# First x in 1 KB pieces, four chunks of w1 in buffers of their own: the start-up of an attention and mixture-of-experts kernel

### What is the reference?

```python
scores = x @ state.T / 8                 # per batch and head
xread = softmax(scores) @ state          # 512 rows
sread = softmax(scores.T) @ x            # 32 rows
t = concat([xread, sread])               # 544 rows x (8 heads x 64) per batch, 2304 x 512 in all
# first mixture: all 8 experts for every row
P = exp(t @ w_gate - max); 8 rounds of dividing by row sums, then by column sums, times N/E
u = sum_e P[:, e] * (relu(t @ w1[e]) @ w2[e])          # w1: 512 x 1024, w2: 1024 x 512
# second mixture: each row goes to one expert
out = gate * sigmoid(u @ w_output_gate)[e] * (relu(u @ r_w1[e]) @ r_w2[e]), e = argmax(u @ r_gate)
```

### What does the change do?

The first batch of x is loaded in four pieces by pairs of heads (`load_first_x`): piece c is heads 2c and 2c + 1, with 4 tokens of 64 values, 1 KB, in one run. It lands in x_first, which lies on slot 1 of x_in, and four copies (`order_x`, pieces 0 and 2 on VectorE, 1 and 3 on ScalarE) put it into slot 2 in the order that the old loads gave. TensorE turns piece c when it is copied. ScalarE's queue now takes pieces 1 and 3 and w1(1) and w1(3), SP's takes state, pieces 0 and 2, w1(0), w1(2), then w2(0), w2(1), w1(4), w2(2) and the rest in a new order. Chunks 2 and 3 of w1 get high and low buffers of their own (w1_more, in the place of w2l of chunks 4 to 7), and chunk 3 a raw one (w1raw_more, in that of slot 3 of w2raw), so loads of w2(3) and the split of w2 chunks 4 to 7 get waits for them. Splits of w1 stand earlier in ScalarE's list, those of chunks 4, 5 and 6 earlier in VectorE's; the split of state into stTh moves from ScalarE to VectorE; the turn of the scores stands ahead of the product of chunk 0; POOL loads x of batch 1 once one chunk of w1 is split.

```diff
@@ -132,6 +132,11 @@
         stT_bd, _ = place("stT_bd", [P, PAIRS, 2 * NS], F32, acc_at + 4 * 4 * J * D)
         lgT, _ = place("lgT", [2 * E, N], F32, xT_at)
         st_in, _ = place("st_in", [P, B * G, 2, DH], F32, h_at)
+        x_first, _ = place("x_first", [P, H, J * DH], F32, acc_at + 4 * J * D)
+        w1_more, _ = place("w1_more", [P, 2, 2, BANK], F32R, w2_at + 4 * CF * D + 4 * 4 * D)
+        w1raw_more, _ = place("w1raw_more", [P, BANK], F32, h_at + 4 * 4 * BANK + 4 * 3 * D)
         first_out, _ = place("first_out", [P, OUT_RING, BANK], F32, acc_at + 4 * J * D)
         a1, _ = place("a1", [P, J * H * NS], F32, sT_at)
         a2, _ = place("a2", [P, G, BANK], F32, sT_at + 4 * CF * P)
@@ -205,7 +210,8 @@
         PS = ctx.enter_context(nc.psum_tensor("PS", [P, 8, BANK], F32))
         x_loaded = [sem(f"x_loaded{b}") for b in range(B)]
-        x0_loaded = [sem(f"x0_loaded{j}") for j in range(J)]
+        x0_loaded, x0_copied = [sem(f"x0_loaded{c}") for c in range(CD)], [sem(f"x0_copied{c}") for c in range(CD)]
+        w1_more_loaded = sem("w1_more_loaded")
         zeroed = sem("zeroed")
         state_loaded, gates_loaded = sem("state_loaded"), sem("gates_loaded")
         pool_made = sem("pool_made")
@@ -273,6 +279,21 @@
                 return s_step, m - 2 * CD + 1
             return sw_done, 2 * (m - 2 * CD) + 2
+        def w1_parts(m):
+            if m in (2, 3):
+                return w1_more[:, m - 2, 0, :], w1_more[:, m - 2, 1, :]
+            return w1h[:, m % 2, :], w1l[:, m % 2, :]
+        def w1_raw(m):
+            return w1raw_more[:, :] if m == 3 else w1raw[:, m % W1_RING, :]
+        def w1_here(m):
+            if m == 3:
+                return w1_more_loaded, 16
+            return w1_loaded[m % W1_RING], 16 * (m // W1_RING + (0 if m % W1_RING == 0 and m else 1))
         def chunks_at(i):
             e, ls = i // XS, i % XS
@@ -337,20 +358,25 @@
             src = x[b].rearrange("h (p j) d -> j p h d", j=J)[j]
             queue.dma_start(x_in[:, (b + 2) % 3, j, :].rearrange("p (h d) -> p h d", h=H), src).then_inc(
-                x_loaded[b] if b else x0_loaded[j], 16)
+                x_loaded[b], 16)
+        def load_first_x(queue, c):
+            src = x[0, 2 * c:2 * c + 2].rearrange("h (p j) d -> p h (j d)", j=J)
+            queue.dma_start(x_first[:, 2 * c:2 * c + 2, :], src).then_inc(x0_loaded[c], 16)
         @block.sync
         def _(sp):
             def load_w1(m):
                 e, half, c = chunk_of(m)
-                if m >= W1_RING:
+                if m > W1_RING:
                     sp.wait_ge(w1_lo, m - W1_RING + 1)
-                sp.dma_start(w1raw[:, m % W1_RING, :], w1[e, c * P:(c + 1) * P, half * BANK:(half + 1) * BANK]).then_inc(
-                    w1_loaded[m % W1_RING], 16)
+                sp.dma_start(w1_raw(m), w1[e, c * P:(c + 1) * P, half * BANK:(half + 1) * BANK]).then_inc(w1_here(m)[0], 16)
             def load_w2(k):
                 if k >= W2_RING:
                     sp.wait_ge(w2_ready, k - W2_RING + 1)
+                if k == 3:
+                    sp.wait_ge(w1_lo, CD)
                 e, fc = k // CF, k % CF
                 sp.dma_start(w2raw[:, k % W2_RING, :], w2[e, fc * P:(fc + 1) * P, :]).then_inc(w2_loaded[k % W2_RING], 16)
@@ -394,24 +420,24 @@
                     sp.dma_start(swraw[u * NS:(u + 1) * NS, q % SW_RING, :, :], src[u]).then_inc(sw_loaded[q % SW_RING], 16)
             sp.dma_start(st_in[:, :, 0, :], state.rearrange("b (g r) n d -> (r n) (b g) d", r=4)).then_inc(state_loaded, 16)
-            load_x_rows(sp, 0, 0)
-            load_x_rows(sp, 0, 1)
-            load_w1(1)
-            load_w1(3)
+            load_first_x(sp, 0)
+            load_first_x(sp, 2)
+            load_w1(0)
+            load_w1(2)
+            load_w2(0)
+            load_w2(1)
+            load_w1(4)
+            load_w2(2)
             direct_sw(0)
-            load_w2(0)
-            load_w1(4)
+            load_w1(5)
             direct_sw(1)
             direct_sw(2)
-            load_w2(1)
             direct_sw(3)
-            load_w1(5)
+            load_w1(6)
+            load_w2(3)
             for k in range(CD):
                 store_sw(k)
-            load_w1(6)
             load_w1(7)
-            load_w2(2)
-            load_w2(3)
             for k in (CD, CD + 1):
                 direct_sw(k)
                 store_sw(k)
@@ -481,7 +507,7 @@
             step(pool.affine_select(out=ident[:, :], in_=ident[:, :], compare_op=ALU.not_equal, fill=1.0,
                                     base=0, pattern=[[-1, P]], channel_multiplier=1))
-            pool.wait_ge(w1_hi, 3)
+            pool.wait_ge(w1_hi, 1)
             for j in range(J):
                 load_x_rows(pool, 1, j)
             pool.wait_ge(sw_first, 16 * OUT_RING)
@@ -623,12 +649,13 @@
             def states_w1(m, bank):
                 _, _, c = chunk_of(m)
-                for hi, lo in ((stTh, w1h), (stTh, w1l), (stTl, w1h)):
+                w_hi, w_lo = w1_parts(m)
+                for k, (st, w) in enumerate(((stTh, w_hi), (stTh, w_lo), (stTl, w_hi))):
                     for u in range(2):
                         rows = slice(u * 64, (u + 1) * 64)
-                        last = mm(PS[:, bank + u, :], hi[rows, c, :, :].rearrange("p b n -> p (b n)"), lo[rows, m % 2, :],
-                                  start=(lo is w1h and hi is stTh), stop=(hi is stTl))
-                        if hi is stTl:
+                        last = mm(PS[:, bank + u, :], st[rows, c, :, :].rearrange("p b n -> p (b n)"), w[rows, :],
+                                  start=(k == 0), stop=(k == 2))
+                        if k == 2:
                             last.then_inc(sw_done, 1)
             def rows_w1(m, bank):
@@ -668,21 +695,18 @@
                     last = tr(PS[:, 4 + k // 4, (k % 4) * P:(k % 4 + 1) * P],
                               st_in[:, k, :, :].rearrange("p u d -> p (u d)"), ident[:, :])
                 last.then_inc(stT_done, 1)
-                for j in range(J):
-                    pe.wait_ge(x0_loaded[j], 16)
-                    for c in range(CD):
-                        last = tr(PS[:, c, j * P:(j + 1) * P], x_in[:, 2, j, c * P:(c + 1) * P], ident[:, :])
-                        if j == J - 1:
-                            last.then_inc(xT_done, 1)
+                for c in range(CD):
+                    pe.wait_ge(x0_copied[c], 1)
+                    x_turn(0, c, c)
                 pe.wait_ge(stT_ready, 2)
                 pe.wait_ge(xT_ready, 4)
                 states_scores(0, 0, 4)
                 states_scores(0, 1, 5)
-                pe.wait_ge(st_lo, 2)
-                states_chunk(0, 6)
                 pe.wait_ge(s2_ready, 2)
                 scores_turn(0, 0, 0)
                 scores_turn(0, 1, 1)
+                pe.wait_ge(st_lo, 2)
+                states_chunk(0, 6)
                 states_chunk(1, 2)
                 pe.wait_ge(sw_out[0], 1)
                 pe.wait_ge(sw_out[1], 1)
@@ -1073,11 +1097,11 @@
         def _(act):
             A = nc.scalar.activation
-            load_x_rows(act, 0, 2)
-            load_x_rows(act, 0, 3)
-            for m in (0, 2):
+            load_first_x(act, 1)
+            load_first_x(act, 3)
+            for m in (1, 3):
                 e, half, c = chunk_of(m)
-                act.dma_start(w1raw[:, m, :], w1[e, c * P:(c + 1) * P, half * BANK:(half + 1) * BANK]).then_inc(w1_loaded[m], 16)
+                act.dma_start(w1_raw(m), w1[e, c * P:(c + 1) * P, half * BANK:(half + 1) * BANK]).then_inc(w1_here(m)[0], 16)
             def copy_x(b, c, bank):
                 act.wait_ge(xT_done, CD * b + c + 1)
@@ -1128,10 +1152,18 @@
                 A(lgT[:, i * S:i * S + n], PS[0:2 * E, bank, 0:n], ACT.Copy).then_inc(lgT_ready, 1)
             def high_w1(m):
-                act.wait_ge(w1_loaded[m % W1_RING], 16 * (m // W1_RING + 1))
-                if m >= 2:
+                act.wait_ge(*w1_here(m))
+                if m in (4, 5):
+                    act.wait_ge(*chunk_used(m - 4))
+                elif m >= 6:
                     act.wait_ge(*chunk_used(m - 2))
-                A(w1h[:, m % 2, :], w1raw[:, m % W1_RING, :], ACT.Copy).then_inc(w1_hi, 1)
+                A(w1_parts(m)[0], w1_raw(m), ACT.Copy).then_inc(w1_hi, 1)
+            def order_x(c):
+                act.wait_ge(x0_loaded[c], 16)
+                A(x_in[:, 2, :, c * P:(c + 1) * P].rearrange("p j (h d) -> p h j d", h=2),
+                  x_first[:, 2 * c:2 * c + 2, :].rearrange("p h (j d) -> p h j d", j=J), ACT.Copy).then_inc(x0_copied[c], 1)
             def high_w2(k):
                 act.wait_ge(w2_loaded[k % W2_RING], 16 * (k // W2_RING + 1))
@@ -1177,6 +1209,7 @@
             def attention_first():
                 act.wait_ge(pool_made, MADE_FIRST)
                 A(att_small[:, 120:121], ident[:, 0:1], ACT.Copy)
+                order_x(1)
                 act.wait_ge(zeroed, 1)
```

(57 more changed lines are left out.)

### Where does the old version spend its time?

How to read it: one execution, slowest core, us unless ns; L and a number is a source line. 1 busy time by engine, 2 the same in 40 slices (tenths; PEclk the granted TensorE clock), 3 DMA queues, 4 the chain that set the end, 5 groups by cost and what they waited for, 6 DMA issues and landing times.

```text
span 1609.4 us, 20505 instructions
## 1 busy us (share of the span) xinstructions
PE 1554.0 (97%) x7280; PEld 1254.0 (78%) x7281; DVE 632.9 (39%) x1013; ACT 516.6 (32%) x875; POOL 59.3 (4%) x81
## 2 busy tenths in 40 slices
PE   4999999999999999999999999999999986999996
PEld 3788868878877887788778878877888875888885
DVE  4464564335333433333343334333422235545221
ACT  4443352234223313322332233233312232534121
POOL 1000000000000000000000000000000001111110
PEclk8999999999999999999999999999999987999998
DMA  7710153134123403331242124122300233433110
GB/s 209 203 34 18 55 182 93 53 99 130 33 79 95 128 14 105 106 98 33 88 132 70 53 84 140 39 79 75 103 26 27 92 131 131 164 132 138 39 46 11
DMA packets 100340, 143.57 MB, mean 89 GB/s; under 512 B 20704, under 2 KB 53472, under 8 KB 100256
## 3 DMA queue, kind: packets, MB, share of 16 engines
q1 hardware_dynamic: 93728, 128.55, 25.1%
q0 software_dynamic: 4160, 12.85, 2.7%
q10 hardware_dynamic: 2368, 1.05, 0.3%
HBM read 98.88 MB, written 43.25 MB: 88 GB/s over the span
## 4 chain that ended last, share of the span: by engine, by line
PE 94%; DVE 2%; DMA 1%; ACT 1%; issue 1%; SPq 0%; ACTq 0%; POOL 0%; DVEq 0%; POOLq 0%
PE PS L859 15%; PE PS L860 14%; PE PS L861 14%; PE PS L845 7%; PE PS L847 7%; PE PS L846 7%; PE PS L629 3%; PE PS L1009 2%; PE PS L1032 2%; PE PS L1011 2%; PE PS L1033 2%; PE PS L1010 2%; PE PS L1034 2%; PE PS L1019 1%; PE PS L899 1%; PE PS L619 1%
## 5 line engine op out<-in xcount | busy, mean ns | idle before, releaser
L859 PE MATMUL PS<-w2h,hTh 128*128 128x512 f32 x1024 | 408.6, 399 | 0.0
L1496 DVE SCALAR_TENSOR_TENSOR hTl<-PS,hTh 128x512 fp32r<-128x512 f32 x256 | 177.0, 692 | 575.6 <-ACT hTh L1163 575.5
L860 PE MATMUL PS<-w2l,hTh 128*128 128x512 f32 x1024 | 399.7, 390 | 0.0
L861 PE MATMUL PS<-w2h,hTl 128*128 128x512 f32 x1024 | 399.4, 390 | 0.0
L1163 ACT ACTIVATE hTh<-PS 128x512 fp32r<-128x512 f32 x256 | 153.0, 598 | 673.8 <-PE PS L847 673.8
L859 PEld LDWEIGHTS PS<-w2h,hTh 128*128 128x128 f32 x1024 | 192.6, 188 | 58.6 <-DVE hTl L1496 18.9
L861 PEld LDWEIGHTS PS<-w2h,hTl 128*128 128x128 f32 x1024 | 192.5, 188 | 41.2
L860 PEld LDWEIGHTS PS<-w2l,hTh 128*128 128x128 f32 x1024 | 192.9, 188 | 37.3
L845 PE MATMUL PS<-aTh,swh 128*128 128x512 f32 x512 | 202.0, 395 | 7.8 <-DVE swl L1492 6.8
L846 PE MATMUL PS<-aTl,swh 128*128 128x512 f32 x512 | 200.1, 391 | 0.0
L847 PE MATMUL PS<-aTh,swl 128*128 128x512 f32 x512 | 200.1, 391 | 0.0
(11 more groups left out here) (227 smaller groups left out, 1584.6 us busy)
## 6 DMA issues: line engine op xcount, KB each, us to landing
sw_rows<-swout SPq DMA_DIRECT2D x124, 256.0 KB, 2.4
swraw<-sw_rows SPq DMA_DIRECT2D x496, 64.0 KB, 2.3
raw<-in_moe_w SPq DMA_DIRECT2D x10, 2048.0 KB, 8.6
w1raw<-in_moe_w SPq DMA_DIRECT2D x70, 256.0 KB, 3.3
w2raw<-in_moe_w SPq DMA_DIRECT2D x64, 256.0 KB, 2.7
x_rows<-acc SPq DMA_DIRECT2D x16, 256.0 KB, 2.8
x_in<-in_x POOLq DMA_DIRECT2D x12, 256.0 KB, 5.5
sw_rows<-first_out SPq DMA_DIRECT2D x4, 256.0 KB, 5.6
```

The source lines that it names most:

```text
L859: mm(PS[:, 4 + j, :], hTh[:, i % 2, ts], w2h[:, fc, :], start=(fc == 0), stop=False)
L860: mm(PS[:, 4 + j, :], hTh[:, i % 2, ts], w2l[:, fc, :], start=False, stop=False)
L861: last = mm(PS[:, 4 + j, :], hTl[:, i % 2, ts], w2h[:, fc, :], start=False, stop=(fc == CF - 1))
L1496: V.scalar_tensor_tensor(out=hTl[:, i % 2, :], in0=PS[:, 0, :], scalar=0.0, in1=hTh[:, i % 2, :].bitcast(F32), op0=ALU.max, op1=ALU.subtra ...
```

### What were the times without the change?

| | us |
|---|---|
| median of three runs | 1611.46 |
| the profiled execution, its own time | 1611.17 |
| its span, first to last instruction | 1609.4 |
| TensorE busy | 1554.0 (97%) |
| VectorE busy | 632.9 (39%) |
| ScalarE busy | 516.6 (32%) |
| mean granted TensorE clock | 0.981 |

### Faster or slower?

The edit saved 0.62% of the run time.

| | before | after |
|---|---|---|
| median of the runs (of 5 each), us | 1610.44 | 1597.99 |
| lowest to highest | 1606.06 to 1612.12 | 1597.13 to 1599.39 |
| profiled execution, its own time | 1611.17 | 1597.13 |
| its span | 1609.4 | 1595.4 |

The ratio is 0.9938, with a 95% interval of 0.9922 to 0.9953: 12.5 us less by the medians, 14.0 between the two profiled executions. The forecast was 10.7. Beside later kernels the changed kernel ran once more, at 1599.47 against 1608.78: 9.3 us (0.995, 0.9933 to 0.9966).

A forecast was written before the change was run, and what follows sets the result against it. TensorE, busy 97% of the span, bounds the kernel, so only an earlier start can gain. 5.6 + 5.8 + 0.3 - 1.0 = 10.7 us off 1611.17 gives 1600.5 us; range 1596.5 to 1606.0.

The forecast's parts named there:

- x in 1 KB pieces: Loading the first x: x in at 7.5 us, xT whole at 11.65, L587 starting 1.4 us earlier, between 0.5 and 1.5.
- the 340 taken: First loads of state and x: DMA rate assumed at 340 GB/s, as most bytes are in runs of 1 KB and more.
- The cover: Start-up: the four ordering copies of x are hidden behind TensorE's turns, which end at 10.9 us, not 11.69.
- The first rival, x late: Loading the first x: slow pieces lose 1 us of the first 1.4, giving 1601.5 us; chance 0.12.
- The queue step: Copies of swout into swraw: with POOL's x load earlier, direct_sw(3) lands 2.1 us after its issue instead of 5.4.
- the second rival: Copies of swout into swraw: they stay slow, 3.3 us lost, giving 1603.8 us; chance 0.12.
- cost nothing: ScalarE before hidden(0): high_w1(2) to high_w1(5) move into time it had spent waiting, at no cost on this path.
- From hidden(0) to output(0): Stretch between these two starts: 14.8 us before, 9.0 foretold, output(0) at 37.0, 5.8 won.
- The three things named: Between hidden(0) and output(0): lower clock returning earlier, keep_sw(4) waiting for swout stores, w1l(4) and w1l(5) ready by 28.5.
- the third rival: Before output(0): stores slowed by batch 2's x load hold keep_sw(4) and (5), 5 us lost, 1605.5 us; chance 0.12.
- From output(0) to hidden(2): Stretch between these two starts: 4.15 us before, 3.8 foretold with hidden(2) waiting for the split of h, 0.3 won.
- What hidden(2) gains, the end gains: After hidden(2): no further gaps on TensorE, so an earlier start there carries to the end.
- The rival that would have made the kernel slower: Routing stage: granted clock low for 34 us more, giving 1617.5 us; chance 0.04.

The follow-up runs named there:

- e3: Changed kernel with the first x in 256-byte runs again, without x_first and the four copies: 1601.06 us.
- e1: Kernel before with only POOL's load of x of batch 1 released after one split chunk of w1, not three: 1605.11 us against 1610.78, ratio 0.997.
- e2: Changed kernel with POOL's load of x of batch 1 issued late, at 17.54 us instead of 11.89: 1601.62 us.
- e7: Changed kernel with w1(7) ahead of the stores, batch 2's x load later, high_w1(5) behind copy_weights, exp_states and sum_states later: 1596.20 us.
- e8: Changed kernel run once more, unchanged, beside others on one chip: 1599.47 us (1596.07 to 1600.92).
- e4: Changed kernel with ScalarE's and VectorE's lists, from copy_weights and low_weights on, in the order of before: 1602.67 us.
- e10: Changed kernel with split chunks 2 and 3 of w1 back in the ring of two, raw buffer of chunk 3 kept: 1599.72 us.

### Why was the prediction right, and where it was not?

**x in 1 KB pieces.** The DMAs ran at 359 GB/s between 5.0 and 7.6 us, against 218 before. Half of these bytes were in the 2 KB runs of the weights, but between 3.8 and 5.0 us, with runs of 256 bytes and 1 KB alone, it was already 362. Both are above the 340 taken. They are also above 274, the estimate that the rule of the Trainium skill on small descriptors gave for 1 KB runs ("DMA: Bandwidth & Descriptors", "Why small descriptors are slow (HBM only)"), so the trace does not agree with that rule alone. Still the last piece for VectorE came at 8.3 and not 7.5: 2.04 MB had passed by then, not 1.83, as more of the weights ran beside it. The cover held: the 16 turns ran without a gap and xT was whole at 11.3 (11.65 foretold). L613 starts at 11.45, 1.7 us before L587's 13.15 and a little more than the 1.5 given; e3 prices the pieces at 1.3 of it, but hidden(0) keeps only 0.9 of that. The first rival, x late, fell.

**hidden(0).** 26.72 against 28.0. The term that was mis-sized is L587, moved at its old 3.68 us: it took 1.94. With that and the 0.2 us of the start, the rest of the working would give 26.0, so 0.7 us went the other way. The queue step was right (e1, e2), and the second rival fell. Wrong was that high_w1(2) to (5) "cost nothing" on this path. w1(5) was issued at 18.27 and landed at 23.6 only, under POOL's bytes until 20 and under the copies of SP's own queue after that. ScalarE waited 1.74 us for it, with copy_weights behind. Little of this reaches hidden(0): e7, where copy_weights goes first, has aTh at 22.69 instead of 24.17, but then waits for the copies of swout until 24.97, and its hidden(0) is 0.4 us earlier than e8's. I had also written that SP's queue would hold w1(4) and w2(2) alone.

**From hidden(0) to output(0).** 8.4 us against 9.0. The 14.8 of before were counted from 48.35, where the chain enters output(0); from its first matmul, at 48.00, they are 14.4, so 6.0 us were won and not 5.8. The three things named are there: the clock at 0.50 in hidden(0) and back by 30.2, VectorE's keep_sw(4) waiting 1.4 us for a store until 32.40, chunks 5 and 6 with 0.4 us of waits in all. e4 shows the order of the lists as the cause; the third rival (a wait in place of the one removed) fell.

**From output(0) to hidden(2).** 4.5 us against 3.8. The wait for the split of h is there (1.5 us). Its reason is only half the one named: high_h(1) stands behind high_w1(7) and exp_states on ScalarE, but the low part also stands on VectorE behind low_w2(1) and sum_states (1.2 us, to 38.86), of which the prediction said nothing. Past hidden(2) I had charged 1.0 us to POOL's load of batch 2; up to hidden(3) it is 0.4 (5.95 us against 5.59). keep_sw(6) waited 3.2 us for the copies, which cost TensorE 0.2 at chunk 7 in this profile and 1.7 in e10.

**The sum.** 10.7 us were foretold; it was 12.5 and 9.3 by the medians of two sets of runs, and 14.0 by the profiles. By the stations the terms came out as 6.9 (5.6 foretold), 6.0 (5.8), -0.1 (0.3) and -0.4 (-1.0), which is 12.4. So three of the four terms are right to 0.6 us, and the first is 1.3 too small, for L587. "What hidden(2) gains, the end gains" holds up to the end of the loop over experts (12.1); behind it the clock gave 0.9 more in this pair of profiles, and gives or takes up to 3 us in others. The rival that would have made the kernel slower, by the clock of the routing stage, did not come. That the forecast lies between the two medians is in part luck: the executions of the kernel before spread over 1605 to 1613, and the profile that the sum started from is one near 1611, which makes up for part of what L587 was mis-sized by.

### What carries over to other kernels?

When a bulk load can be let go earlier or later, ask which small transfer on another queue it meets: here moving 1 MB by 6 us was worth 3 us with nothing else changed (e1). In a start-up written out by hand, read what stands ahead of a late operation in the list of its engine: 6.3 of 12.4 us came from the order of two lists, and most of the next wait, 1.5 us, stood behind exp_states and sum_states, which nobody waited for yet; e7, which moves them and three other things, has no such wait. The buffers of their own, by themselves, gave 0.5 us at hidden(0) and nothing that the time shows. And when a start-up is tuned by a few us, compare the starts of matmuls behind it and not only the end: here one stretch 1250 us later, of 9.4 to 12.4 us, hid 1.2 of 1.7 us in e7's profile.

### What was not expected of the hardware?

The clock column read 1.00 in the first 17 us of the kernel before while the same matmuls took 1061 ns there and 592 at 64.8 us. So it seems that the granted clock is not shown before its first change, and at the start durations have to be compared.

A load of 1 MB in 256-byte runs on POOL's queue held copies of 64 KB on SP's queue to 6.0 us in the kernel before and 7.0 in e2, against 2.6 with the load moved away (e1) and 2.0 at best in the earlier trace rows. While it ran, POOL's queue had 84.7% of the share to 18.2%, 66.1% to 37.2% in e2 and 59.5% to 35.0% between 15 and 20 us of the changed kernel, not an even split.
